# Row maxima read by groups of two chunks instead of chunk by chunk

## The diff under test

Two chunks make a group; a group fills both banks of `pm`, and VectorE reads both in one instruction. A head has 7 groups of two chunks and one of one chunk. At most one group goes to a step, but for the first head's second step; it stands before the product with the values. On VectorE the group's read stands ahead of the split of that step, and the turning of the row, if the group was the last, behind it. In the steady state the last group comes in the second step of a head, and the third step has none.

```diff
-EARLY_CHUNKS = (3, 4)
-EARLY_SPLIT = 2
-FIRST_CHUNKS = (((2, 0), (3, 2), (0, 1), (0, 1), (1, 0), (1, 1), (0, 0), (2, 0), (2, 1)), ((1, 0), (2, 0), (2, 0), (1, 0), (1, 1), (2, 1), (1, 0), (1, 0), (2, 0)), ((2, 1), (2, 0), (1, 0), (1, 0), (1, 1), (1, 0), (1, 1), (1, 0), (2, 1)))
-CHUNKS = ((1, 0), (2, 0), (1, 1), (0, 0), (1, 1), (2, 1), (1, 0), (1, 0), (2, 1))
-SPLIT_PLACE = (2, 1, 0, 1, 2, 1, 1, 2, 1)
+EARLY_GROUPS = (2, 2)
+EARLY_SPLIT = 1
+FIRST_GROUPS = (1, 2, 1, 1, 1, 1, 1, 1, 1)
+GROUPS = (1, 1, 0, 1, 1, 1, 1, 1, 1)
...
+        def group_chunks(g):
+            return range(2 * g, min(2 * g + 2, NCH))
...
 # TensorE
-            def max_chunk(n, j):
-
-                at, (t, c) = chunk_count(n, j), divmod(j, 3)
-                wait(pe, m_read, at - 1)
-                if j == 0:
+            def max_group(n, g):
+
+                at = group_count(n, g)
+                if g == 0:
                     pe.wait_ge(kh_spread, 64 * (n + 1))
                     pe.wait_ge(q1_spread, 64 * (n + 1))
-                pe.matmul(pm[:, at % 2, 0:MC], q1[:, n % 3, t * P:t * P + P], kh[n % 3][:, c * MC:c * MC + MC],
-                          start=True, stop=True).then_inc(m_filled, 1)
+                wait(pe, m_read, at)
+                for bank, j in enumerate(group_chunks(g)):
+                    t, c = divmod(j, 3)
+                    mm = pe.matmul(pm[:, bank, 0:MC], q1[:, n % 3, t * P:t * P + P],
+                                   kh[n % 3][:, c * MC:c * MC + MC], start=True, stop=True)
+                mm.then_inc(m_filled, 1)
...
                         scores(*nxt)
-                    for head, j in chunks_at(n, kt, 0):
-                        max_chunk(head, j)
+                    for head, g in groups_at(n, kt):
+                        max_group(head, g)
                     pv(n, kt)
-                    for head, j in chunks_at(n, kt, 1):
-                        max_chunk(head, j)
...
 # VectorE
-            def max_chunk(n, j):
-                at, par = chunk_count(n, j), n % 2
+            def max_group(n, g):
+                at, par, chunks = group_count(n, g), n % 2, group_chunks(g)
                 dve.wait_ge(m_filled, at + 1)
-                dve.tensor_reduce(part_max[:, par, j:j + 1], pm[:, at % 2, 0:MC], AX.X, ALU.max).then_inc(m_read, 1)
-                if j == NCH - 1:
-                    dve.wait_ge(m_read, at + 1)
+                dve.tensor_reduce(part_max[:, par, chunks[0]:chunks[-1] + 1], pm[:, 0:len(chunks), 0:MC],
+                                  AX.X, ALU.max).then_inc(m_read, 1)
+
+            def turn_if_last(n, g):
+                if g == NG - 1:
+                    dve.wait_ge(m_read, group_count(n, g) + 1)
                     turn_row(n)
...
                 for kt in range(KT):
-                    if SPLIT_PLACE[kt] == 0:
-                        split_ahead(n, kt)
-                    for head, j in chunks_at(n, kt, 0):
-                        max_chunk(head, j)
-                    if SPLIT_PLACE[kt] == 1:
-                        split_ahead(n, kt)
-                    for head, j in chunks_at(n, kt, 1):
-                        max_chunk(head, j)
-                    if SPLIT_PLACE[kt] == 2:
-                        split_ahead(n, kt)
+                    for head, g in groups_at(n, kt):
+                        max_group(head, g)
+                    split_ahead(n, kt)
+                    for head, g in groups_at(n, kt):
+                        turn_if_last(head, g)
```

More of the change, by code:

```diff
@@ L233, in score_ap, with step_groups, groups_at, group_count @@
             return score_bank(n, kt)[:, :, 0:HQ]
[L235 to L244, removed]
-                if head < HEADS:
-                    yield head, c % NCH
-        def chunk_count(n, j):
-            return NCH * (n - 1) + j
+        def step_groups(n):
+            return GROUPS if n else FIRST_GROUPS
+        def groups_at(n, kt):
+            begun = sum(EARLY_GROUPS) + sum(sum(step_groups(h)) for h in range(n)) + sum(step_groups(n)[:kt])
+            for g in range(begun, begun + step_groups(n)[kt]):
+                head = 1 + g // NG
+                if head < HEADS:
+                    yield head, g % NG
+        def group_count(n, g):
+            return NG * (n - 1) + g
+        def group_chunks(g):
+            return range(2 * g, min(2 * g + 2, NCH))
         def at_step(table, task, n, kt):
@@ L361, in spread_row @@
                 par = m % 2
-                sp.wait_ge(q2_preset[par], 1)
+                sp.wait_ge(q2_preset[m % 2], 1)
                 sp.wait_ge(max_ready, m)
@@ L541, in _ @@
             pe.wait_ge(first_read, NG - 1)
-            for j in range(2):
-                max_chunk(1, j)
+            max_group(1, 0)
             warm(WARM_ROW)
@@ L548, in _ @@
             pe.wait_ge(kl_preset[0], 2)
-            for j in range(2, EARLY_CHUNKS[0]):
-                max_chunk(1, j)
+            for g in range(1, EARLY_GROUPS[0]):
+                max_group(1, g)
             for kt in range(AHEAD - 1):
                 scores(0, kt)
-            for j in range(EARLY_CHUNKS[0], sum(EARLY_CHUNKS)):
-                max_chunk(1, j)
+            for g in range(EARLY_GROUPS[0], sum(EARLY_GROUPS)):
+                max_group(1, g)
             scores(0, AHEAD - 1)
@@ L611, in _ @@
             wait_scored(pe, HEADS, -1)
-            pe.wait_ge(m_read, NCH * (HEADS - 1))
+            pe.wait_ge(m_read, NG * (HEADS - 1))
             for f in range(4):
@@ L926, in _ @@
             turn_row(0)
-            max_chunk(1, 0)
+            max_group(1, 0)
             dve.wait_ge(q2_preset[0], 1)
@@ L934, in split_ahead @@
                     split_p(*nxt)
-            for j in range(1, EARLY_CHUNKS[0] + EARLY_SPLIT):
-                max_chunk(1, j)
+            for g in range(1, EARLY_GROUPS[0] + EARLY_SPLIT):
+                max_group(1, g)
             split_p(0, 0)
-            for j in range(EARLY_CHUNKS[0] + EARLY_SPLIT, sum(EARLY_CHUNKS)):
-                max_chunk(1, j)
+            for g in range(EARLY_GROUPS[0] + EARLY_SPLIT, sum(EARLY_GROUPS)):
+                max_group(1, g)
             split_p(0, 2)
```

## The computation

```python
q_pool = q.reshape(B, H, S // 2, 2, D).mean(axis=3)        # 576 queries a head, D = 64
scores = scale * np.matmul(q_pool, k.transpose(0, 1, 3, 2))  # 576 x 1152
scores = scores - np.max(scores, axis=-1, keepdims=True)
attn = np.exp(scores)
attn = attn / (np.sum(attn, axis=-1, keepdims=True) + 1e-09)
o = np.matmul(attn, v)
# x: 1152 tokens x 512; two layers, d_ff = 2048
h = x @ w_in;  x = (h * np.tanh(softplus(h))) @ w_out
h = x @ w_in2; x = elu(h) @ w_out2
```

## Where the time went without the edit

| | |
|---|---|
| time, median of 3 runs | 661.15 us (660.95 to 661.63) |
| span of the profiled execution | 659.6 us |
| TensorE busy, products | 651.3 us |
| VectorE busy | 408.1 us |
| ScalarE busy | 397.4 us |
| GpSimd busy | 401.8 us |
| 153 to 170 us: TensorE products busy, weight loads busy | 17.00 us, 16.64 us |
| 153 to 170 us: VectorE, ScalarE, GpSimd busy | 13.88 us, 15.57 us, 14.01 us |
| idle before the first product of the scores (line 514) | 2.1 us in all |
| reads of the maxima (line 868) | 225, 549 ns each |

### One profiled run, no edit

The page is one execution under the profiler, slowest core; times in us unless marked ns, Lnnn a source line. Parts: engine busy times, 40 slices in busy tenths (PEclk is TensorE's granted clock), DMA queues, the critical chain, the costliest instruction groups (busy, mean ns, idle before and its releaser), DMA issues.

```text
span 659.6 us, 12301 instructions
## 1 busy us (share of the span) xinstructions
PE 651.3 (99%) x4028; PEld 640.3 (97%) x4028; DVE 408.1 (62%) x642; ACT 397.4 (60%) x740; POOL 401.8 (61%) x354
## 2 busy tenths in 40 slices
PE   8899999999999999999999999999999999999998
PEld 7799999999999999999999999999999999999997
DVE  8787888888887853878688767874433232223222
ACT  7888989888988887667465447764433222222220
POOL 6677797979788684989645455986344422222221
PEclk9999999999999999999999999999999999999999
DMA  6656766675576511312200001222212010001001
GB/s 179 184 154 179 192 181 180 179 213 169 160 188 173 149 44 43 83 65 80 49 0 0 0 16 49 81 65 64 65 65 65 17 48 0 0 0 48 1 1 48
DMA packets 35365, 57.32 MB, mean 87 GB/s; under 512 B 7467, under 2 KB 12662, under 8 KB 35318
## 3 DMA queue, kind: packets, MB, share of 16 engines
q1 hardware_dynamic: 35318, 56.72, 30.4%
HBM read 33.29 MB, written 2.40 MB: 54 GB/s over the span
## 4 chain that ended last, share of the span: by engine, by line
PE 93%; DMA 2%; DVE 2%; SPq 1%; ACT 1%; issue 1%; POOL 0%; DVEq 0%; ACTq 0%
PE pH L586 10%; PE py L601 10%; PE pH L585 10%; PE py L600 10%; PE py L602 10%; PE pH L587 10%; PE pm L500 6%; PE po L529 6%; PE ps L514 6%; PE po L530 5%; PE po L531 5%; PE ps L515 5%; DVE part_max L862 1%; SPq L327 1%; DMA k_pack<-kP 1%
## 5 line engine op out<-in xcount | busy, mean ns | idle before, releaser
L1140 POOL TENSOR_TENSOR gl<-fg,gh 128x384 fp32r<-128x384 f32 x96 | 97.3, 1013 | 162.0 <-ACT gh L794 158.5
L868 DVE TENSOR_REDUCE part_max<-pm 128x1 f32<-128x384 f32 x225 | 117.4, 549 | 29.6 <-PE pm L500 28.6
L971 DVE RECIPROCAL fr<-fd 128x384 f32<-128x384 f32 x48 | 122.5, 2552 | 19.2 <-ACT fd L779 18.2
L586 PE MATMUL pH<-xl,win_h 128*128 (+1 forms) x384 | 128.3, 334 | 0.0
L587 PE MATMUL pH<-xh,win_l 128*128 (+1 forms) x384 | 128.3, 334 | 0.0
L585 PE MATMUL pH<-xh,win_h 128*128 (+1 forms) x384 | 128.3, 334 | 0.0
L602 PE MATMUL py<-gh,wout_l 128*128 128x384 f32 x384 | 128.3, 334 | 0.0
L600 PE MATMUL py<-gh,wout_h 128*128 128x384 f32 x384 | 128.3, 334 | 0.0
L601 PE MATMUL py<-gl,wout_h 128*128 128x384 f32 x384 | 128.3, 334 | 0.0
L1073 POOL TENSOR_TENSOR pl<-p,ph 128x576 fp32r<-128x576 f32 x64 | 91.3, 1433 | 39.5 <-ACT p L703 39.5
L697 ACT ACTIVATE ph<-ps 128x576 fp32r<-128x576 f32 x144 | 93.6, 650 | 27.3 <-PE ps L515 23.7
(11 more groups left out here) (86 smaller groups left out, 1266.4 us busy)
## 6 DMA issues: line engine op xcount, KB each, us to landing
kh<-k_hi SPq DMA_DIRECT2D x58, 144.0 KB, 3.1
w_raw<-w_in SPq DMA_DIRECT2D x32, 256.0 KB, 2.7
w_raw<-w_out SPq DMA_DIRECT2D x32, 256.0 KB, 2.6
q_raw<-qT SPq DMA_DIRECT2D x16, 288.0 KB, 3.1
k_pack<-kP SPq DMA_DIRECT2D x16, 288.0 KB, 3.2
v_raw<-v SPq DMA_DIRECT2D x16, 288.0 KB, 3.6
kl<-k_pack SPq DMA_DIRECT2D x32, 144.0 KB, 2.4
q<-q SPq DMA_DIRECT2D x16, 144.0 KB, 2.5
```

Of the source, the lines that this page charges most:

```text
L586: pe.matmul(out, hi, xb, start=False, stop=False)
L868: dve.tensor_reduce(part_max[:, par, j:j + 1], pm[:, at % 2, 0:MC], AX.X, ALU.max).then_inc(m_read, 1)
L971: dve.reciprocal(fr[:, b, :], fd[:, b, :]).then_inc(r_ready, 1)
```

## Expected

TensorE was taken as the bound in attention; 8 to 10 us of bank stalls, against 4.0 us of bank waits and some of 2.1 us ahead of the scores, gave net plus 3 us or so: 664.0 us, range 659.5 to 671.0.

## Timing with the edit

New time over old: 1.0028, so close to no change.

The changed kernel takes 662.44 us (median of 13 runs, 661.57 to 664.31) against 660.93 us before (13 runs, 660.08 to 661.63). The ratio is 1.0028, 95% interval 1.0019 to 1.0037: slower by 1.9 us (0.0028 x 660.93; the plain difference of the medians is 1.5 us). The spread is 2.7 us after and 1.6 us before.

The account below looks back on a forecast made before the run.

Parts of the forecast that it names:

- The giving up of the second bank: Attention: next group's first weight load waits for the whole read of both banks; 8 to 10 us over 15 heads.
- TensorE sets the pace: Attention: TensorE is the bound, its weight loads busy 16.64 of 17 us from 153 to 170 us.
- VectorE's saving is worth little by itself: VectorE reads 768 columns in 0.95 us instead of twice 0.55; at most some 0.15 us a pair, not the bound.
- A group's cycle of 1.69 us against a step of 1.65 us: Seven groups of a head stall TensorE by some 0.04 us each even when VectorE comes at once; 0.3 us a head.
- Late splits: Where another task makes ScalarE late, the split before the read ends later; 0.1 to 0.3 us two times a head.
- The bank waits of before go: TensorE's waits for the banks of the maxima, 4.0 us in all, are replaced by the new stalls.
- some of the 2.1 us ahead of the scores: Part of TensorE's 2.1 us of waits ahead of the scores is also replaced.
- The row being early matters little: The row ready a step earlier is needed only in the seventh step; saves at most about 1 us of waits.
- nothing else changes: Outside attention, FFN is unchanged.
- Net plus 3 us: Whole kernel: bank stalls of 8 to 10 us against the waits they replace; slower, 664.0 us, chance of slower 0.58.

Follow-up runs that it names:

- two reorderings: Changed kernel with SyncE issuing query moves ahead of those spreading the inverse sums: 665.05 us; the same with GpSimd's multiplication four steps later, ScalarE's rounding one later: 661.92 us.

## Afterwards

### Why the prediction was right in the time and wrong in most of its reason

The main cause of the outcome: while it works on one head, TensorE begins the maxima of a later one, and for these it needs that later head's queries. The change moves this start from the fifth step of a head to the fourth, and in four of the odd heads the queries have not arrived by then. In the profiled run TensorE waits for them four times, 3.5 us in all, and each time the last quarter of the queries landed 0.06 us before the weight load began. With the groups and their common read kept, and the row of maxima that begins in an odd head put one step later, the kernel took 659.85 us instead of 662.44, 2.9 us less by the ratios and 1.1 us faster than before the change (ratio 0.9984). When the moves of the queries were issued later and nothing else was changed, this wait grew to 21.3 us and the kernel to 686.28 us. The giving up of the second bank, which was the forecast's whole reason, is worth at most 1.1 us: with each chunk filled, read and released by itself, in the places of the change, the kernel took 661.63 us, and its wait for the queries was shorter too. With the queries in time, the same edit gave back 0.8 us.

Point by point:

- **TensorE sets the pace, no product is added, VectorE's saving is worth little by itself.** Right. VectorE's busy time fell by 7.4 us (408.1 to 400.7) and the time did not.
- **A group's cycle of 1.69 us against a step of 1.65 us, so 0.04 us lost seven times a head.** This step failed. The cycle was right (1.68 us in the trace), but the step was mis-sized: its products start 0.133 us apart and not 0.13, and the two of 384 columns 0.175 us, so ten of them and a pair take 1.68 us. The cycle just fits, and even heads lost nothing like the 0.3 us that the forecast gave them: they took 14.74 us on average, and 14.71 with each chunk by itself. A difference of 0.04 us cannot be had from times read to 0.01 us and multiplied by ten.
- **Late splits cost 0.1 to 0.3 us two times a head.** Half right: one stall of about 0.2 us, in odd heads only (14.92 against 14.74 us), where a read stands behind a split that waited for ScalarE. The sum also slipped: 0.3 us and two times 0.1 to 0.3 us make 0.5 to 0.9 us a head, and the forecast went on with 0.5 to 0.7. Together with the point before, 8 to 10 us were forecast for the banks; undoing the common read gave back 1.1 us at most.
- **The bank waits of before go, 4.0 us in all, and some of the 2.1 us ahead of the scores.** They went for the most part: 4.0 us became 1.8, and the waits of the weight loads ahead of the scores fell from 3.6 to 1.4 us. But the gain was over-sized. Each head of before had one bank wait of about 0.22 us and took 14.91 us; the even heads took 14.74 without it, and the odd ones 14.92 with the stall behind the late split in its place. The forecast took 5 to 7 us off for this; with the late queries and the common read both taken out, the kernel was 1.9 us below the one before.
- **The row being early matters little, and nothing else changes.** The row did matter little. What was overlooked is the other end of the same shift: when one head's row is finished earlier, the first chunk of the next row stands earlier too (wanted at 101.5 us in head 5, where it had started at 104.0 us), and it has inputs of its own. The forecast looked at the consumer of the output and not at the producers of the input.
- **Net plus 3 us, 664.0 us.** The measured plus is 1.9 us. The sign and the size came out near by luck, because three errors cancelled: some 7 to 9 us too much for the banks, nothing for the queries where they cost about 3 us, and some 3 to 5 us too much for the gain from the waits that go.

The new places of the chunks are good ones by themselves. With the late queries and the common read both taken out, the kernel was 0.28% faster than the one before (659.17 us, ratio 0.9972). It is not shown how much of that comes from the even placing and how much from the different tables for odd and even heads.

### What to carry to other kernels

Whoever moves a piece of work earlier should look at both of its ends: who uses the result, and when its inputs land; here, at the worst place, the last input was issued 1.1 us before the work wanted it, and took 2.1 us to land. Ask this for each parity or phase of the loop, since only odd heads were late. To see whether a wait is an arrival, delay the issue once and look whether that very gap grows. And before the queue is reordered to cure it, try to shift the consumer: two reorderings moved the wait to GpSimd's splits (665.05 us) or to the turned row (661.92 us), while a shift by one step of the row that begins in odd heads gave 659.85 us.

### What the runs showed that was not expected

- One order in SyncE's queue was worth 23 us. With the moves of the queries issued behind two loads of 288 KB, the last 72 KB move of the worst head took 4.3 us from the start of its issue to its landing, against 2.1 us, and the even heads, with room to spare before, waited as well. The waits make 17.8 us of it. Most of the rest is a lower clock: behind the four longest gaps (2.06 to 4.29 us) TensorE was granted 0.50 of its clock, the 1.2 GHz level, for some 3 us each (a mean of 0.58 from 113 to 117 us), which made each of these heads about 1.5 us longer than its wait alone.
- Two reads in a row overlap by 0.08 us on VectorE, so one read of 768 columns (0.95 to 0.96 us) saves only 0.06 us over two back to back, not the 0.15 us that their lengths (0.55 us each) suggest. The Trainium skill, page "VectorE: DVE Perf Modes", section "The TRN2 errata", gives 120 cycles plus one a column from PSUM at 0.96 GHz; by it a read of 768 columns is 925 ns, an estimate by that page, and the trace has about 950 ns. Two reads of the kernel before:

```profile
152.54 1.01 DVE L868 TENSOR_REDUCE part_max<-pm 128x1 f32<-128x384 f32 x2
```

- One of the two longest bank waits of the trace, 1.37 us each in the first head, was worth nothing that could be measured when it was taken out (660.46 against 660.64 us, with the groups one step later in both).
